# Clustered attention and mixer: rough row maxima by whole tiles, two banks to one VectorE reduction

## The diff under test

A rough unit becomes a whole query tile: two matmuls of 384 columns write two neighbouring banks, and a semaphore is raised after the second. One VectorE reduction over both banks (2 x 384 columns) writes its negated maximum straight into the column that is transposed later. The `maximum` operation and the `halfmax` buffer are gone. There are 12 units in a pair, one in a slot. A tile's first matmul waits until the tile before has been reduced; in the very first head, tiles alternate between `ps_x` and two banks of `ps_s`, and it waits for the reduction two tiles back.

```diff
-UNITS = 4 * KC
-OWN = 5
+UNITS = 2 * KC
+OWN = 2
...
-    def rough_bank(q, n):
-        if isinstance(q, int) and q == 0 and n < 2 * KC and n % 4 >= 2:
-            return ps_s[:, n % 2, 0:HALF]
-        return ps_x[:, n % 2, 0:HALF]
+    def rough_banks(q, n):
+        if isinstance(q, int) and q == 0 and n < KC and n % 2:
+            return ps_s[:, 0:2, 0:HALF]
+        return ps_x[:, :, 0:HALF]
...
-        own = 2 * KC if first else OWN
+        own = KC if first else OWN
         if not back:
-            counts = [2, 2, 1] + [0] * (SLOTS - 3)
+            counts = [1, 1] + [0] * (SLOTS - 2)
         elif first:
-            counts = [3, 4, 3, 3, 2, 3, 2, 3, 2, 3, 1, 2]
+            counts = [1, 2, 1, 2, 1, 1, 2, 1, 1, 2, 1, 1]
         else:
-            counts = [2] * SLOTS
+            counts = [1] * SLOTS
...
         def rough(q, i, n):
...
-            if isinstance(q, int) and q == 0 and n < 2 * KC:
-                if n >= 4:
-                    pe.wait_ge(halfmax_ready, n - 3)
+            if isinstance(q, int) and q == 0 and n < KC:
+                if n >= 2:
+                    pe.wait_ge(rowmax_ready, n - 1)
             else:
-                pe.wait_ge(halfmax_ready, UNITS * q + n - 1)
+                pe.wait_ge(rowmax_ready, UNITS * q + n)
             r = slice(0, ROWSA[h])
-            pe.matmul(rough_bank(q, n), q1[i][h][r, t * P:(t + 1) * P],
-                      k1[i][h][r, half * HALF:(half + 1) * HALF], start=True, stop=True).then_inc(rough_ready, 1)
+            for half in range(2):
+                mm = pe.matmul(rough_banks(q, n)[:, half, :], q1[i][h][r, t * P:(t + 1) * P],
+                               k1[i][h][r, half * HALF:(half + 1) * HALF], start=True, stop=True)
+            mm.then_inc(rough_ready, 1)
 
         def max_rows(q, h):
-            pe.wait_ge(max_step, 2 * q + h + 1)
+            pe.wait_ge(rowmax_ready, UNITS * q + KC * (h + 1))
...
-        def half_maximum(q, n):
-            dve.wait_ge(rough_ready, UNITS * q + n + 1)
-            dve.tensor_reduce(halfmax[:, n // 2, n % 2:n % 2 + 1], rough_bank(q, n), AX.X,
-                              ALU.max).then_inc(halfmax_ready, 1)
-
-        def maximum(q, h):
-            dve.wait_ge(halfmax_ready, UNITS * q + 2 * KC * (h + 1))
-            tiles = halfmax[:, KC * h:KC * (h + 1), :].rearrange("p (a t) c -> p a t c", a=2)
-            dve.tensor_reduce(maxcol[:, h, :, :, 0].rearrange("p t a -> p a t"), tiles, AX.X, ALU.max,
-                              negate=True).then_inc(max_step, 1)
+        def row_maximum(q, n):
+            h, t = n // KC, n % KC
+            dve.wait_ge(rough_ready, UNITS * q + n + 1)
+            dve.tensor_reduce(maxcol[:, h, t % 3, t // 3, 0:1], rough_banks(q, n), AX.XY, ALU.max,
+                              negate=True).then_inc(rowmax_ready, 1)
...
                 for u, (ahead, m) in enumerate(units):
-                    half_maximum(p + ahead, m)
-                    if (ahead, m) == (0, UNITS - 1):
-                        maximum(p, 1)
-                    if (ahead, m) == (1, 2 * KC - 1):
-                        maximum(q, 0)
+                    row_maximum(p + ahead, m)
                     between(n, u)
```

More of the change, by code:

```diff
@@ L134, in build @@
     cfirst = sb(attn, "cfirst", [P, KC * 4])
-    halfmax = sb(attn, "halfmax", [P, 2 * KC, 2])
     maxcol = sb(attn, "maxcol", [P, 2, KC // 2, 2, G])
@@ L201, in build @@
     second_in = [sem(f"second_in{h}") for h in range(2)]
-    rough_ready = sem("rough_ready"); max_step = sem("max_step"); maxrow_ready = sem("maxrow_ready"); maxrow_begun = sem("maxrow_begun")
-    maxrow_kept = sem("maxrow_kept"); halfmax_ready = sem("halfmax_ready")
+    rough_ready = sem("rough_ready"); maxrow_ready = sem("maxrow_ready"); maxrow_begun = sem("maxrow_begun")
+    maxrow_kept = sem("maxrow_kept"); rowmax_ready = sem("rowmax_ready")
     vhi_done = sem("vhi_done"); vparts_done = sem("vparts_done"); plo_done = sem("plo_done")
@@ L843, in rough @@
         def rough(q, i, n):
-            h, t, half = n // (2 * KC), n % (2 * KC) // 2, n % 2
-            if n % (2 * KC) == 0:
+            h, t = n // KC, n % KC
+            if t == 0:
                 pe.wait_ge(k1_in[h], 16 * (q + 1))
@@ L985, in _ @@
             sims(1, 1, 0, 1, t, ps_v[:, 0, :])
-        for n in range(2 * KC):
-            if n == 2 * KC - 2:
+        for n in range(KC):
+            if n == KC - 1:
                 pe.wait_ge(q_zeroed, 2)
@@ L1310, in _ @@
         choose(1, 1, 2, ps_v[:, 0, :])
[L1311 to L1314, removed]
+        for n in range(KC):
+            if n in (1, 2, 3):
+                choose(1, n + 2, n + 2, ps_v[:, 0, :])
+            if n == KC - 1:
                 has_keys(1)
-            half_maximum(0, n)
-        maximum(0, 0)
+            row_maximum(0, n)
         low(0, 0, 0)
@@ L1331, in _ @@
         for n in range(OWN):
-            half_maximum(PAIRS - 1, UNITS - OWN + n)
-        maximum(PAIRS - 1, 1)
+            row_maximum(PAIRS - 1, UNITS - OWN + n)
         dve.wait_ge(x_ready, X_GIVEN + PPB)
```

## The computation

```python
q_assign = argmax(einsum('bhsd,hcd->bhsc', q_n, c_n)); k_assign = argmax(...)   # 16 clusters
mask = q_assign[:, :, :, None] == k_assign[:, :, None, :]
scores = scale * matmul(q, k.transpose(0, 1, 3, 2))
scores = where(mask, scores, -1e9)
scores = scores - max(scores, axis=-1, keepdims=True)
attn = exp(scores); attn = attn / (sum(attn, axis=-1, keepdims=True) + 1e-09)
out = matmul(attn, v)
# then: x = moe(x) with sigmoid gate and squared relu; x = mixer(x) over tokens and channels
```

## The kernel as it stood

| | |
|---|---|
| time, median of 3 runs | 710.36 us (708.61 to 711.17) |
| profiled execution, its own time | 709.97 us |
| its span | 708.2 us |
| TensorE busy, share of the span | 683.7 us, 97% |
| VectorE busy | 377.5 us, 53% |
| ScalarE busy | 297.9 us, 42% |
| GpSimd busy | 213.8 us, 30% |
| mean granted TensorE clock | 0.971 of full |
| chain that ended last | TensorE 80%, VectorE 11%, issue 4%, ScalarE 2% |

### Its profile

How to read it: one execution, slowest core, us unless ns; L and a number is a source line. 1 busy time by engine, 2 the same in 40 slices (tenths; PEclk the granted TensorE clock), 3 DMA queues, 4 the chain that set the end, 5 groups by cost and what they waited for, 6 DMA issues and landing times.

```text
span 708.2 us, 10890 instructions
## 1 busy us (share of the span) xinstructions
PE 683.7 (97%) x3739; PEld 631.0 (89%) x3739; DVE 377.5 (53%) x664; ACT 297.9 (42%) x631; POOL 213.8 (30%) x181
## 2 busy tenths in 40 slices
PE   7699999999999999989999999999999999999998
PEld 5487878888888887789999999998999999999998
DVE  5837587777778777975672544457422130230210
ACT  1336776676777777864261524212120120120210
POOL 7665665656665649100000000249000000000000
PEclk7559999999999999999999999999999999999999
DMA  7080707062542603131000000262000000000000
GB/s 226 2 222 1 197 4 201 24 178 59 142 108 48 146 11 118 31 103 48 0 0 0 0 0 1 83 185 90 1 1 24 22 0 33 11 0 33 11 11 33
DMA packets 29952, 42.69 MB, mean 60 GB/s; under 512 B 15328, under 2 KB 18144, under 8 KB 29920
## 3 DMA queue, kind: packets, MB, share of 16 engines
q1 hardware_dynamic: 29920, 42.28, 21.4%
HBM read 22.61 MB, written 3.15 MB: 36 GB/s over the span
## 4 chain that ended last, share of the span: by engine, by line
PE 80%; DVE 11%; issue 4%; ACT 2%; POOLq 1%; DMA 1%; DVEq 0%; ACTq 0%
PE ps_s L1007 8%; PE ps_s L1008 8%; PE ps_s L1009 8%; PE ps_v L1008 8%; PE ps_v L1009 8%; PE ps_v L1007 8%; PE ps_v L904 7%; PE ps_s L880 4%; PE ps_x L857 4%; PE ps_s L881 3%; DVE halfmax L1232 3%; PE ps_s L818 2%; PE ps_x L1007 2%; PE ps_x L1008 2%; PE ps_x L1009 2%
## 5 line engine op out<-in xcount | busy, mean ns | idle before, releaser
L1232 DVE TENSOR_REDUCE halfmax<-ps_x 128x1 f32<-128x384 f32 x186 | 101.1, 553 | 57.7 <-PE ps_x L857 56.2
L543 POOL TENSOR_TENSOR plo<-whole,phi 128x768 fp32r<-128x768 f32 x42 | 76.7, 1825 | 66.1 <-ACT phi L643 65.3
L857 PE MATMUL ps_x<-k,q 128*128 128x384 f32 (+1 forms) x186 | 90.6, 490 | 5.9 <-DVE halfmax L1232 4.6
L794 ACT ACTIVATE h2h<-ps_s 128x384 fp32r<-128x384 f32 x48 | 23.6, 492 | 155.4 <-PE ps_s L1009 155.4
L904 PE MATMUL ps_v<-probs,vones 128*128 128x384 f32 x200 | 81.5, 495 | 0.1
L880 PE MATMUL ps_s<-q,k 128*128 128x384 f32 x192 | 72.0, 375 | 0.5 <-ACT q L632 0.5
L1421 DVE SCALAR_TENSOR_TENSOR h2l<-ps_s,h2h 128x384 fp32r<-128x384 f32 x48 | 26.7, 557 | 74.6 <-ACT h2h L794 74.6
L881 PE MATMUL ps_s<-q,k 97*128 97x384 f32 (+1 forms) x192 | 66.4, 346 | 0.0
L1008 PE MATMUL ps_s<-ul,c1h 128*128 128x384 f32 x192 | 64.2, 335 | 0.0
L1007 PE MATMUL ps_v<-h2h,c2h 128*128 128x384 f32 x192 | 64.2, 334 | 0.0
L1009 PE MATMUL ps_v<-h2h,c2l 128*128 128x384 f32 x192 | 64.2, 334 | 0.0
(11 more groups left out here) (180 smaller groups left out, 1706.3 us busy)
## 6 DMA issues: line engine op xcount, KB each, us to landing
stage<-in_w_ch SPq DMA_DIRECT2D x8, 768.0 KB, 4.6
k<-kh SPq DMA_DIRECT2D x28, 192.0 KB, 3.5
q<-qh SPq DMA_DIRECT2D x28, 192.0 KB, 3.6
qraw<-in_q_t SPq DMA_DIRECT2D x8, 384.0 KB, 4.6
kraw<-in_k_t SPq DMA_DIRECT2D x8, 384.0 KB, 4.9
vones<-in_v SPq DMA_DIRECT2D x16, 192.0 KB, 4.4
out_t<-result SPq DMA_DIRECT2D x16, 192.0 KB, 1.9
k<-kl SPq DMA_DIRECT2D x14, 192.0 KB, 3.8
```

Source lines behind the costliest of these rows:

```text
L543: pool.tensor_tensor(plo[k % 2][:, :], whole[k % 2][:, :], f32(phi[k % 2][:, :]), ALU.subtract).then_inc(plo_done, 1)
L857: pe.matmul(rough_bank(q, n), q1[i][h][r, t * P:(t + 1) * P], k1[i][h][r, half * HALF:(half + 1) * HALF], start=True, stop=True).then_inc( ...
L1232: dve.tensor_reduce(halfmax[:, n // 2, n % 2:n % 2 + 1], rough_bank(q, n), AX.X, ALU.max).then_inc(halfmax_ready, 1)
```

## A guess before measuring

TensorE was taken to bound the attention pairs, with at most 18.6 us hanging on waits for row maxima; half was expected to go, 710.4 - 9.3 = 701 us, 8 times in 10 within 694 to 709.5.

## Timing with the edit

Change in run time: +2.6%.

| | before | after |
|---|---|---|
| time, median | 710.76 us (4 runs) | 729.92 us (726.69 to 731.53, 4 runs) |
| ratio, 95% interval | | 1.0263 (1.0225 to 1.0301) |
| profiled execution, its span | 709.97, 708.2 us | 728.62, 726.8 us |
| TensorE busy, share of the span | 97% | 95% |
| VectorE busy | 377.5 us | 371.9 us |

A forecast was written before the change was run, and what follows sets the result against it.

The forecast's parts named there:

- That TensorE bounds the pairs: While the attention pairs run, up to about 300 us, TensorE is the bound; VectorE waited 44.7 us for it.
- The price of the merged reduction: On VectorE, one reduction over 768 columns takes 945 ns against 1,104 ns for two, saving 15 us over 96 tiles.
- The two rows it was taken from: Profile rows of VectorE reductions: 384 columns in 552 ns, 12 columns in 167 ns, read as 1.02 ns a column.
- That at most 18.6 us hang on the order, all of them waits for the row maxima: TensorE's waits for VectorE ahead of rough scores: 9.1 and 3.9 us in the pairs, 3.9 and 1.7 us at the start.
- That these stalls would halve: Half of TensorE's 18.6 us of waits on the row maxima was expected to go, 710.4 - 9.3 = 701 us.
- the next tile comes a slot later and one wait per slot is left instead of two: Each tile must be read whole before the next, but that comes a slot, over 2 us, later, with one wait per slot.
- The 1,644 ns of the onehot: One of choose's VectorE operations, 1,644 ns, said to sit between two reductions of one slot, where the stalls come.
- The way out on the other side: Reduction behind choose holds both banks, so two matmuls meet each stall: 13.0 us doubled, about 723 us; slower by over 0.5%: 0.10.

## Looking back

### Why the forecast of 701 us was wrong and the kernel became slower

The main cause is that whole tiles moved the rough products to other places in the order of the work, not that one reduction does what two did. The kernel went from 710.8 to 729.9 us. With the merge alone undone in the changed kernel it stayed at 727.6. With three places in the order changed and the merge kept (the next pair's first tile a slot later, the onehot behind the next reduction, one division moved from slot 10 to slot 6) it ran in 709.2 us, where the kernel before took 709.9 on the same chip.

**That TensorE bounds the pairs** was right. The weight loads of rough products waited 28.6 us after against 9.4 us before, and for a pair in the middle 3.3 us more of these waits went with 3.2 us more of time.

**The price of the merged reduction** was right, 945 ns forecast and 953 measured, 2.2 us less for VectorE per pair. (The two rows it was taken from give 1.03 ns a column, not 1.02, and then 949 ns.) That this pays where TensorE waits for VectorE did not follow. With the onehot and the divisions in still other places, so that TensorE did wait, a pair took 33.1 us with the merge and 33.0 without it. The tile that came late waited 1.50 us with it and, for its first half, 1.10 without, because a first bank is free after 384 columns and not after 768, and for its second half another 0.28.

**That at most 18.6 us hang on the order, all of them waits for the row maxima,** was the step that cost most. It put everything else that a rough product waits for at nothing. Five half units of a pair had been left for its own step, two and a half tiles; the change made it two tiles, so the next pair's first tile came half a slot earlier. It needs key masks that ScalarE copies. The copy had ended 0.33 us before the unit that needs it began; now the tile waited 1.3 to 2.1 us for it in each pair, 9.1 us in all. With three tiles left instead of two the kernel took 719.8 us, 10.1 us less; the same shift put into the kernel before cost that one 7.3 us. The forecast costed the waits that the profile showed. A margin of 0.33 us is not a wait and stands in no such row; it has to be read from the timeline, as the gap between a producer's end and its user's start. The sum itself was also too large for what it named: 3.9 of the 18.6 us are matmuls whose weight loads wait at the same moments and were counted already.

**That these stalls would halve** was wrong: for late reductions alone, weight loads waited 17.7 us instead of 9.1. The step that failed was that the next tile comes a slot later and one wait per slot is left instead of two, so that stalls go. A half unit had waited for the second one back, so the spacing in time was a slot before as well. Two tiles in each pair now wait longer. Slot 5's waited 1.55 us instead of 0.92: the reduction it waits for stands behind the last of `choose`'s operations, as it did before, and that one, the onehot, now took 2.07 us instead of 1.60. Putting the onehot behind that reduction removed the wait of 1.55 us, left one of 0.30 us at the next tile, and brought the time from 729.9 to 725.5 us. Slot 0's tile waited 1.0 us where it had not waited in the middle pairs, because the product of slot 10's division took 1.87 us instead of 0.29.

**The 1,644 ns of the onehot** was read as its work. Its shortest execution was 557 ns; the longer ones all ran beside a GpSimd operation. The same holds for the division's product, 0.29 us alone and 1.87 us in slot 10 after the change. With GpSimd's operation beside it cut from 1.85 to 0.84 us, the product took 0.85 us, slot 0's wait went, and the kernel took 721.5 us. The Trainium skill, "SBUF — State Buffer", section "SBUF: two separate sides", says that a VectorE operation with two SBUF inputs and a GpSimd operation that reads SBUF exclude each other for the whole instruction; the traces agree, with 1.87 us beside 1.85 us and 0.85 us beside 0.84 us. So a shift in VectorE's order changes how long its operations are: the onehot began 0.64 us after GpSimd's operation before, and 0.16 us after it in the changed kernel, and became 0.47 us longer.

**The way out on the other side** named the right direction, 723 us by doubled stalls, but its mechanism, both banks held, accounts for 2.3 us of the 19.2, less than the two intervals leave open. The masks were not among the rivals.

What stays open: by medians the masks gave 10.1 us, the onehot 4.4 and the shorter GpSimd operation 8.4, together 22.9, while the kernel with all three places changed gained 20.7. The runs were made on different chips; as ratios to the kernel before on the same chip the three are 9.7, 4.6 and 7.5 us, together 21.8, and the whole 19.9. With intervals of some 3 us either way on each it is not shown that they fail to add up. Nor is it shown what the merge itself is worth when no tile waits: the moves of the onehot and the division also took the kernel before to 707.5 us, so at nearly the same order the merged kernel is 1.7 us behind, within overlapping intervals.

### What to carry to other kernels

When units of work are joined, every count in them is rounded anew; for each unit that moved, list all that it waits for, and read from the timeline how long before its start each of these had ended, not only what it waited for. Work taken off an engine that is late only now and then need not pay: here 2.2 us less for VectorE in each pair made no pair shorter. Where an operation of one engine lengthens beside one of another, its mean time in the profile is not its price; compare it with its shortest execution. Then move such operations behind the reduction that others wait for, and measure every move: the same kernel with one division three slots earlier, in slot 8 instead of 11, went from 709.2 to 716.3 us (0.9983 to 1.0075 of the kernel before). Here the moves without the merge were best, 707.5 us, 0.9956 (0.9932 to 0.9979) of the kernel before.

### What the hardware showed that was not expected

- VectorE's product of two SBUF operands (128 x 128, 0.29 us alone) lasted until the GpSimd operation beside it ended: 1.87, 0.85 and 1.80 us beside 1.85, 0.84 and 1.82 us. `scalar_tensor_tensor` in place of `tensor_tensor` did the same, 1.86 us. A GpSimd copy with one input held it as well as a subtraction with two.
- The reductions from PSUM kept their length: all 93 in the trace after took 940 to 959 ns, also one that began at 212.52 us, wholly beside a GpSimd operation from 212.27 to 214.10 us.
- Idle time of a weight load can be put down to an engine that had long been done: at 153.56 us, in the kernel before with the next pair's first unit moved earlier, the profile named a reduction that had ended 0.88 us before, and the copy that the matmul waited for 0.22 us before.
- A reduction over two banks (2 x 384 columns) takes 953 ns, 2 x 552 ns for two over one bank each.
